# Both matmuls of a layer as seven block products, with the gated values kept in DRAM between two phases

**Profile.** One profiled execution on the slowest core, in us unless ns is written; L12 is line 12 of the kernel. 1 busy time (PEld: TensorE's weight loads), 2 busy tenths in 40 slices (PEclk: granted clock), 3 DMA queues, 4 the chain that ended last, 5 costly groups with the idle time before them and its releaser, 6 DMA issues. The chain is left out here.

```text
span 1691.8 us, 28004 instructions
## 1 busy us (share of the span) xinstructions
PE 1672.3 (99%) x11361; PEld 1504.0 (89%) x11361; DVE 1051.9 (62%) x1581; ACT 726.3 (43%) x1182; POOL 336.8 (20%) x431
## 2 busy tenths in 40 slices
PE   8899999999999999999999999999999999999999
PEld 7888988898899999999999899999999999999998
DVE  8856656755646755555557755555557866666664
ACT  4555555555544433333334433443344533333332
POOL 6755534643105300000005300000005300000000
PEclk9899999999999999999999999999999999999999
DMA  8343333443212322222223311111112422222221
GB/s 219 81 117 103 108 109 105 118 115 103 71 44 97 131 75 78 79 75 75 78 78 107 104 53 51 52 54 52 51 53 86 138 79 78 76 77 78 78 69 56
DMA packets 129024, 145.86 MB, mean 86 GB/s; under 512 B 47488, under 2 KB 73088, under 8 KB 128896
## 3 DMA queue, kind: packets, MB, share of 16 engines
q1 hardware_dynamic: 79152, 127.95, 23.1%
q10 hardware_dynamic: 49744, 16.13, 3.8%
HBM read 96.86 MB, written 47.19 MB: 85 GB/s over the span
## 5 line engine op out<-in xcount | busy, mean ns | idle before, releaser
L1240 DVE TENSOR_TENSOR g_lo<-g_raw,g_hi 128x1024 fp32r<-128x1024 f32 x144 | 188.7, 1313 | 11.6 <-ACT g_raw L932 11.6
L920 ACT COPY x_sum<-xy 128x256 f32<-128x256 f32 x144 | 52.6, 366 | 294.8 <-PE xy L626 294.8
L624 PE MATMUL xy<-xr_hi,w1r_hi 128*128 128x256 f32 x576 | 166.5, 289 | 6.6 <-DVE w1s_lo L1344 3.2
L1207 DVE TENSOR_TENSOR x_sum<-xy,x_sum 128x256 f32<-128x256 f32 x144 | 60.7, 421 | 171.0 <-ACT x_sum L920 171.0
L625 PE MATMUL xy<-xr_lo,w1r_hi 128*128 128x256 f32 x576 | 163.9, 285 | 0.0
L626 PE MATMUL xy<-xr_hi,w1r_lo 128*128 128x256 f32 x576 | 163.8, 284 | 0.0
L709 PE MATMUL acc<-g_hi,w_hi 128*128 128x512 f32 x400 | 163.2, 408 | 0.0
L1231 DVE TENSOR_TENSOR g_raw<-zw,x_sum 128x512 f32<-128x512 f32 x144 | 99.1, 689 | 96.4 <-PE zw L626 96.3
L710 PE MATMUL acc<-g_lo,w_hi 128*128 128x512 f32 x400 | 156.8, 392 | 0.0
L711 PE MATMUL acc<-g_hi,w_lo 128*128 128x512 f32 x400 | 156.6, 391 | 0.0
L529 POOL TENSOR_TENSOR w_sum<-w_raw 128x256 f32<-128x256 f32 x13 | 12.5, 962 | 707.4 <-DMA w_raw<-in_moe_w_in_dram 706.7
(11 more groups left out here) (216 smaller groups left out, 4855.3 us busy)
## 6 DMA issues: line engine op xcount, KB each, us to landing
partial<-y_stage SPq DMA_DIRECT2D x72, 256.0 KB, 2.0
y_part<-partial SPq DMA_DIRECT2D x18, 1024.0 KB, 6.0
x_raw<-first_layer_t SPq DMA_DIRECT2D x18, 1024.0 KB, 8.0
x_raw<-attended_t SPq DMA_DIRECT2D x10, 1024.0 KB, 8.1
first_layer_t<-y_stage SPq DMA_DIRECT2D x36, 256.0 KB, 2.0
out_dram<-y_stage SPq DMA_DIRECT2D x36, 256.0 KB, 2.0
w_raw<-in_moe_w_in_dram SPq DMA_DIRECT2D x16, 512.0 KB, 4.5
kv_stage<-in_v_dram SPq DMA_DIRECT2D x56, 144.0 KB
```

Source lines behind the costliest of these rows:

```text
L624: nc.tensor.matmul(dst, s_hi[i], m_hi[i], start=first and i == 0, stop=False, skip_group_check=True)
L1240: nc.vector.tensor_tensor(g_lo[:, p], g_raw[:, p % 2], g_hi[:, p].bitcast(fp32), ALU.subtract)\
```

**Starting point.**

| what | before |
| --- | --- |
| median of 3 runs | 1691.77 us (1689.41 to 1692.2) |
| profiled execution, its span | 1691.8 us |
| TensorE matmul busy | 1672.3 us, 99%, 11361 instructions |
| VectorE busy | 1051.9 us, 62%, 1581 instructions |
| ScalarE busy | 726.3 us, 43%, 1182 instructions |
| GpSimd busy | 336.8 us, 20%, 431 instructions |
| mean granted TensorE clock | 0.994 |
| TensorE busy from 1270 to 1680 us | 409.93 of 410 us |
| load of weights of 512 KB, issue to landing | 4.5 us |
| VectorE sum of 128x256 with an operand in PSUM | 0.42 us |
| DMA | 145.86 MB, mean 86 GB/s |

**Reference program.**

```python
k_p = k.reshape(B, H, Sp, pool, D).mean(axis=3)          # B 8, H 8, S 576, D 64, pool 8
v_p = v.reshape(B, H, Sp, pool, D).mean(axis=3)
attn = softmax(scale * q @ k_p.T)                        # q 8 x 8 x 576 x 64
x = (attn @ v_p).transpose(0, 2, 1, 3).reshape(4608, 512)
h = x @ w_in;  g = h / (1 + exp(-h));             x = g @ w_out     # w_in 512 x 2048, w_out 2048 x 512
h = x @ w_in2; g = h * clip(h + 3, 0, 6) / 6;     out = g @ w_out2
```

**Modification.** Each layer now has two phases over all nine blocks. Phase one makes the first product for all eight pairs of a block, gates them, and stores the gated values of each pair to DRAM (512 KB). Phase two loads them pair by pair, VectorE makes the sums of blocks for the pair after the one in work, ScalarE rounds them, VectorE makes the low part, and TensorE does the second product also with seven block products, of 256 columns each, into eight PSUM banks (two sets of four). At the end of a block VectorE combines the four banks of a set. One array of weights with their sums, `w_hi` and `w_lo` (seven blocks of 256 per pair), serves all four phases and is refilled from one phase to the next; GpSimd makes the sums of the weights for every pair, and VectorE all the low parts. The partial outputs in DRAM are gone. Attention is planned over the 16 chunks of a block of phase one instead of the 40 places of a step.

```diff
-PASSES = 4
-HF = DF // 2
-NF = HF // P
-NPAIR = NF // 2
-STEPS = PASSES * NB
+LAYERS = 2
+NP = DF // (2 * P)
+PAIRS = NB * NP
...
+CHUNKS = [(kind, 2 * g + i) for g in range(NP // 2) for kind in ("a", "b") for i in range(2)]
...
+PRODUCTS = [("P1", 0, 0, 2, 0), ("P7", 4, 4, 2, 1), ("P2", 2, 2, 0, 0), ("P6", 5, 5, 0, 1),
+            ("P4", 3, 6, 1, 0), ("P5", 1, 1, 1, 1), ("P3", 6, 3, 3, 0)]
+OPENS = ("P1", "P2", "P4", "P3")
+CLOSES = ("P7", "P6", "P5", "P3")
...
-    part_dram = nc.dram_tensor("partial", (2, NB, NK, P, BLK), fp32, kind="Internal").ap()
+    g_dram = nc.dram_tensor("hidden", (LAYERS, NB, NP, P, 2 * BLK), fp32, kind="Internal").ap()
...
+            def store_g(n):
+
+                s, p = divmod(n, NP)
+                layer, blk = divmod(s, NB)
+                if layer == 0:
+                    sp.wait_ge(silu_done, n + 1)
+                else:
+                    sp.wait_ge(swish_done, n - PAIRS + 1)
+                sp.dma_start(g_dram[layer, blk, p], g_raw[:, n % 3].rearrange("p a n -> p (a n)")).then_inc(g_stored[n % 3], 16)
+
+            def load_g(n):
+
+                r, p = divmod(n, NP)
+                layer, blk = divmod(r, NB)
+                if n >= 3:
+                    sp.wait_ge(g_split, n - 2)
+                else:
+                    sp.wait_ge(x_stored, 16 * STORED[TILES])
+                    sp.wait_ge(kv_pooled, HEADS)
+                sp.wait_ge(g_stored[n % 3], 16 * (n // 3 + 1))
+                sp.dma_start(g_in[:, n % 3, :4].rearrange("p a n -> p (a n)"), g_dram[layer, blk, p]).then_inc(g_loaded[n % 3], 16)
+
+            def store_y(r, i):
...
+                    load_row(2 * s, range(2, H))
+                if not last:
                     load_x(s + 1)
+                for p in range(0, NP, 2):
+                    if last:
+                        load_w(1, p)
+                        load_w(1, p + 1)
+                    store_g(NP * s + p)
+                    if p + 1 < NP - 1:
+                        store_g(NP * s + p + 1)
+                    if p == 0:
+                        load_row(2 * s + 1, range(H))
+                    if p == 2:
+                        load_row(2 * s + 2, range(2))
...
-            def unit(s, j, f):
-                ps, blk = divmod(s, NB)
-                if blk == 0 and (j == 0 or s < FREE and j == 1):
-                    pe.wait_ge(w2_split, ps * NF + f + 1)
-                if f % 2 == 0 and (j == 0 or s < FREE and j == 1):
-                    pe.wait_ge(g_split, s * NPAIR + f // 2 + 1)
-                if f == 0:
-                    if s == 0 and j < 2:
-                        pe.wait_ge(first_s_read, 2 * CT)
-                    if 1 <= s < FREE and j < 2:
-                        pe.wait_ge(bank_read[6 + j], USED[s][6 + j])
-                    if s > FREE:
-                        pe.wait_ge(acc_read, NK * (s - 1) + j + 1)
-                    elif s == FREE and j >= 2:
-                        pe.wait_ge(bank_read[j - 2], USED[FREE - 1][j - 2])
-                    elif NK * s + j >= 2:
-                        pe.wait_ge(acc_read, NK * s + j - 1)
-                dst = acc_bank(s, j)[:]
-                cols = slice(f % 2 * BLK, (f % 2 + 1) * BLK)
-                g = [t[:, f // 2, cols] for t in (g_hi, g_lo)]
-                if ps < 2:
-                    w = [t[:, f, j * P:(j + 1) * P] for t in (w2_hi, w2_lo)]
-                    nc.tensor.matmul(dst, w[0], g[0], start=f == 0, stop=False)
-                    nc.tensor.matmul(dst, w[0], g[1], start=False, stop=False)
-                    last = nc.tensor.matmul(dst, w[1], g[0], start=False, stop=f == NF - 1)
-                else:
-                    w = [t[:, f] for t in (w2_hi, w2_lo)]
-                    g = [t[:, j * P:(j + 1) * P] for t in g]
-                    nc.tensor.matmul(dst, g[0], w[0], start=f == 0, stop=False)
-                    nc.tensor.matmul(dst, g[0], w[1], start=False, stop=False)
-                    last = nc.tensor.matmul(dst, g[1], w[0], start=False, stop=f == NF - 1)
-                if f == NF - 1:
-                    last.then_inc(acc_done, 1)
+            def second(r, p):
+
+                layer, blk = divmod(r, NB)
+                n = NP * r + p
+                if blk == 0:
+                    pe.wait_ge(w_split, NP * (2 * layer + 1) + p + 1)
+                pe.wait_ge(g_split, n + 1)
+                for i in range(2):
+                    if p == 0 and blk:
+                        pe.wait_ge(y_ready[i], r)
+                    elif p == 0 and i:
+                        pe.wait_ge(xy_read, PAIRS * (layer + 1))
+                        pe.wait_ge(h_done, PAIRS * (layer + 1))
+                    elif p == 0 and layer == 0:
+                        for bank in (0, 1, 6, 7):
+                            pe.wait_ge(bank_read[bank], USED[bank])
+                    elif p == 0:
+                        pe.wait_ge(y_ready[1], NB)
+                    for name, wb, gb, bank, half in PRODUCTS:
+                        dst = sets[layer][i][bank][:, half * HB:(half + 1) * HB]
+                        w = [t[:, p, wb * HB:(wb + 1) * HB] for t in (w_hi, w_lo)]
+                        g = [g_hl[:, n % 3, hl, gb * HB:(gb + 1) * HB] for hl in range(2)]
+                        (s_hi, s_lo), (m_hi, m_lo) = (g, w) if layer else (w, g)
+                        s_hi, s_lo = s_hi[:, i * P:(i + 1) * P], s_lo[:, i * P:(i + 1) * P]
+                        nc.tensor.matmul(dst, s_hi, m_hi, start=p == 0 and name in OPENS, stop=False, skip_group_check=True)
+                        nc.tensor.matmul(dst, s_hi, m_lo, start=False, stop=False, skip_group_check=True)
+                        done = nc.tensor.matmul(dst, s_lo, m_hi, start=False, stop=p == NP - 1, skip_group_check=True)
+                        if p == NP - 1 and name in CLOSES:
+                            done.then_inc(block_done, 1)
+                if p < NP - 1:
+                    done.then_inc(pair_done, 1)
 
...
+            def round_w(ph, p):
+
+                act.wait_ge(w_summed, 4 * (NP * ph + p + 1))
+                if ph == 0 and p >= 3:
                     act.wait_ge(v_summed, 2)
                     act.wait_ge(first_added, 15)
                     act.wait_ge(k_next_summed, 2)
+                nc.scalar.activation(w_hi[:, p], w_raw[:, p], ACT.Copy).then_inc(w_rounded, 1)
+
+            def round_g(n):
+
+                j = n % PAIRS
+                act.wait_ge(g_added, 4 * (n + 1))
+                if j == 0:
+                    act.wait_ge(a_done, 2 * (n + PAIRS))
+                elif j == 1:
+                    act.wait_ge(zw_done, n - 1 + PAIRS)
+                elif j == 2:
+                    for i in range(3):
+                        act.wait_ge(g_stored[i], 16 * (n - 2 + PAIRS) // 3)
+                else:
+                    wait_pair(act, n - 3)
+                nc.scalar.activation(g_hl[:, n % 3, 0], g_in[:, n % 3].rearrange("p a n -> p (a n)"), ACT.Copy).then_inc(g_rounded, 1)
+
...
+            def split_w(ph, p):
+
+                dve.wait_ge(w_rounded, NP * ph + p + 1)
+                nc.vector.tensor_tensor(w_lo[:, p], w_raw[:, p], w_hi[:, p].bitcast(fp32), ALU.subtract).then_inc(w_split, 1)
+
+            def split_g(n):
+
+                dve.wait_ge(g_rounded, n + 1)
+                nc.vector.tensor_tensor(g_hl[:, n % 3, 1], g_in[:, n % 3].rearrange("p a n -> p (a n)"),
+                                        g_hl[:, n % 3, 0].bitcast(fp32), ALU.subtract).then_inc(g_split, 1)
+
+            def add_g(n):
+
+                b11, b12, b21, b22, t3, t2, t4 = (g_in[:, n % 3, i] for i in range(7))
+                dve.wait_ge(g_loaded[n % 3], 16 * (n // 3 + 1))
+                nc.vector.tensor_tensor(t3, b22, b12, ALU.subtract).then_inc(g_added, 1)
+                dve.wait_ge(g_added, 4 * n + 1)
+                nc.vector.tensor_tensor(b12, b12, b11, ALU.subtract).then_inc(g_added, 1)
+                dve.wait_ge(g_added, 4 * n + 2)
+                nc.vector.tensor_tensor(t2, b22, b12, ALU.subtract).then_inc(g_added, 1)
+                dve.wait_ge(g_added, 4 * n + 3)
+                nc.vector.tensor_tensor(t4, b21, t2, ALU.subtract).then_inc(g_added, 1)
+
+            def finish_y(r, i):
+
+                layer = r // NB
+                n, done = 4 * (2 * r + i), 8 * r + 4 * i
+                y = y_stage[:, i]
+                one, two, three_, four = ([t[:].rearrange("p (a n) -> p a n", a=2) for t in sets[layer][i]])
+                scale = 1.0 / 6.0 if layer else 1.0
+                c12, low = (2, y[:, 1:4:2]) if layer else (1, y[:, 2:4])
+                dve.wait_ge(y1_copied, 2 * r + i + 1)
+                dve.wait_ge(block_done, done + 2)
+                if r:
+                    dve.wait_ge(y_stored[i], 16 * r)
+                nc.vector.scalar_tensor_tensor(y[:, 0:5:4], one, scale, y[:, 5].unsqueeze(1).to_broadcast([P, 2, HB]),
```

(269 more changed lines are left out.)

780 lines of the change are left out of this document (277 added, 503 removed), and 5 rows, old and new, of the table PLAN_FIRST.

**After the run.** Run time went up by 1.3%.

The change made the kernel a little slower: 1713.07 us (median of 4 runs, 1712.77 to 1717.24) against 1691.99 us (median of 4), a ratio of 1.013 with a 95% interval of 1.0115 to 1.0146. That is less than 2%, but clear of the noise. The forecast was 1659 us.

What follows compares the result with a forecast made beforehand. TensorE was taken to bound the kernel, through the number of matmuls issued and their pitch. Sum: 1692 - 58 (matmuls) + 5 (block ends) + 15 (changes of phase) + 5 (attention) = 1659 us, range 1637 to 1694.

Steps and rivals of the forecast that it cites:

- The matmuls: Second product of both layers: 3456 wide matmuls, 784 us, become 6048 narrow ones, 726 us, removing 58 us.
- The changes of phase: Refilling weights between phases: load, four GpSimd sums, rounding and split follow each other; three changes cost about 5 us each, 15 in all.
- The block ends: Second phase: split of a block's second pair comes just in time; 0 to 1 us for each of 16 blocks, 5 in all.
- Attention: Attention in the denser first phase: 5 us allowed.
- The way to the slower side: SyncE's gated-value stores behind head loads: 10 us in each of seven attention steps, about 1730 us with other costs; slower 0.12.

**Why the prediction was wrong.**

The kernel became 1.3% slower, 1713.07 against 1691.99 us, where 1659 us were forecast, 33 us less. The main cause is the refilling of the weights between the phases. With the refill left out (all phases on the first weights), and all else of the change in place, the kernel took 1668.7 us: 44 us less than with it, and 23 us less than the kernel before. The forecast had given the refill 15 us.

The terms, as read from the profiled executions, add up to the 19 us by which the span grew: 58 us less for the matmuls; 57 more at the changes of phase, 9 at the block ends, 9 in the steps with attention and 2 at the end.

**The matmuls.** The forecast said that 3456 matmuls of 512 columns at 0.227 us become 6048 of 256 at 0.120 us, 58 us less. Right: in the second phase they start 0.120 us apart, and the two layers' matmuls at their pitch take 58 us less.

**The changes of phase: the step that failed.** The forecast gave the three changes 5 us each, 15 in all, for the refill; they lost 62 us where the kernel before lost 5 in its changes of pass. The chain was named (load after the last use, four sums, rounding, low part) and its length was about right: 11.7 us in the trace for the first pair, where the forecast's own 4.5 for the load, 3.8 for the sums and 2.1 for the low part come to 10.4 without the rounding. What was wrong is the price, 5 us for each change, for which no working was given, as if one short wait stood there. The chain comes 24 times, eight times at each change. ScalarE and VectorE work in order, and the steps of the gate stand behind each rounding and each low part. In the third change the first rounding waited 6.65 us for its weights, the gate's copy and sum came behind it, and TensorE waited 6.16 us for that sum.

Taken apart by runs: with no refill 1668.7 us; with the rounding and the low parts alone, done on old weights, 1686.9 us; with the sums on GpSimd besides, 1691.0 us; with the loads and the real weights 1713.1 us. So 18 us come with the rounding and the low parts, 4 us with the sums, 22 us with the loads, each to about 2 us. The 22 us go with waits: in the kernel after ScalarE's roundings wait 24.8 us for the sums of weights at the changes, and without the loads they do not wait for them at all. That the 18 us come from a VectorE with too little room (busy 41 of 45 us in the first block of a phase) is read from the trace and was not shown by a run of its own. Moving the rounding and low parts of six pairs two chunks later gave back 4.6 us of the median.

A smaller part was given nothing in the forecast, the hand-over itself: with no refill the changes still lose 14 us, 9 of them in the first block of the last phase, where VectorE has the gate's last step and eight sums of gated values to do before the low part for which TensorE waits 5.1 us.

**The clock.** The forecast left out that such waits cost more than themselves. From 500 us on, about 170 matmuls of the layers start 0.213 us apart instead of 0.120, 16 us lost, which are part of the 62; with no refill there are 38, 4 us. This is one such place, 3.8 us of waiting and soon after it the lower clock, 1.2 instead of 2.4 GHz (granted between 920 and 930 us: 0.83), from the timeline of the kernel after:

```profile
924.05 0.39 PE L670 MATMUL acc<-g_hl,w_hi 128*128 128x256 f32 x1 [3.80 <-DVE g_hl L1255]
924.27 0.28 PE L671 MATMUL acc<-g_hl,w_hi 128*128 128x256 f32 x1
...
925.66 0.42 PE L670 MATMUL att<-g_hl,w_hi 128*128 128x256 f32 x1
925.88 0.42 PE L671 MATMUL att<-g_hl,w_hi 128*128 128x256 f32 x1
...
928.87 0.28 PE L670 MATMUL xy<-g_hl,w_hi 128*128 128x256 f32 x1
```

By the Trainium skill, "TensorE: Matmul & The Clock Gate", section "Back-to-back issue gap", a matmul of N columns takes N / 1.2 ns at the lower clock. The trace agrees: 256 columns, 0.213 us.

**The block ends.** The forecast allowed 0 to 1 us for each of 16 ends of a block in the second phase, 5 us in all, because VectorE combines eight banks there and the low part for the second pair of the next block comes just in time. So it was: TensorE waits before the second pair, 0.65 us each time, 9 us with the fourteen that are no change of phase. The kind was right and each end is within the range given for it; the sum was nearly twice the size.

**Attention.** 5 us were allowed; six of the blocks with attention lose 107 us beside their matmuls where they lost 101, and the start with the first block 3 us more, 9 in all. The way to the slower side that was named, stores of gated values held up behind the head loads in SyncE's queue, did not happen: a block with attention lasts 58 us as against 59 us for a step before. The kernel did get slower, but in another place, so the chance of 0.12 given to slower was not for the reason that came true.

**What to carry to other kernels.**

An array of weights that is refilled in place turns every refill into a chain that can only start at the last use. The chain's length is not its price: 24 of them, 11.7 us long where one was read, cost 44 us here, 1.8 us each. Count instead the work that they add to each engine, and look which engines stand still in order while a load is on its way, and what of other work is queued behind them. When a change fills an engine that was half idle (VectorE from 62% to 77%, 85 to 90% in the blocks behind a change), ask first what burst of other work the same engine owes at the borders of stages. A gain in TensorE's work is worth only what the borders leave of it: here 58 us gained and 57 us more lost at three borders.

**What the runs showed of the hardware.**

A matmul of 256 columns with its own weights keeps a pitch of 0.120 us and one of 512 columns 0.227 us, in fp32r and at the full clock: seven products instead of eight at half the width are worth 7.5% (336 x 0.120 against 192 x 0.227 us), not 12.5%.

In this trace VectorE's low part, which has two inputs in SBUF, and GpSimd's sums, which read SBUF too, hold each other up. From the timelines of the two engines in the first change, kernel after:

```profile
522.68 0.73 POOL L515 TENSOR_TENSOR w_raw<-w_raw 128x256 f32<-128x256 f32 x1
523.49 2.39 POOL L517 TENSOR_TENSOR w_raw<-w_raw 128x256 f32<-128x256 f32 x1
...
522.74 2.55 DVE L1250 TENSOR_TENSOR w_lo<-w_raw,w_hi 128x1792 fp32r<-128x1792 f32 x1 [3.17 <-ACT w_hi L939]
```

A sum takes 0.73 us alone and 2.39 us when it begins within VectorE's low part; a low part takes 2.02 us alone (as that of the gated values at 1451.91 us) and 2.55 us when it begins within a sum. By the Trainium skill, "SBUF — State Buffer", section "Who interferes with whom", a VectorE instruction with two inputs in SBUF contends with a GpSimd instruction that reads SBUF, the ports that the two share are locked by one of them at a time, and the order of issue decides which one is held up. The trace agrees within 0.2 us: the sum that began at 523.49 ends at 525.88, 0.6 us after the low part, about its own 0.73 us.
